# First four token tiles of a fused attention and two-layer-stack kernel: outputs written transposed in 32-column blocks, opening loads spread over two queues

**Trace summary.** How to read it: one execution, slowest core, us unless ns; L and a number is a source line. 1 busy time by engine, 2 the same in 40 slices (tenths; PEclk the granted TensorE clock), 3 DMA queues, 4 the chain that set the end, 5 groups by cost and what they waited for, 6 DMA issues and landing times.

```text
span 677.5 us, 14918 instructions
## 1 busy us (share of the span) xinstructions
PE 669.6 (99%) x5577; PEld 568.0 (84%) x5577; DVE 433.1 (64%) x764; ACT 279.3 (41%) x448; POOL 193.8 (29%) x179
## 2 busy tenths in 40 slices
PE   8989999999999999999999999999999999999998
PEld 6868888888888888888888888888899999999998
DVE  7598775454545555454644434467788888888873
ACT  3554444232333234233432234444445555555552
POOL 8663343043403342233303301000132333333310
PEclk9899999999999999999999999999999999999999
DMA  8535542133302440222203220130144444444431
GB/s 238 179 98 157 171 134 79 40 114 91 87 0 81 106 120 18 80 83 81 82 22 104 64 86 1 32 93 32 63 148 161 152 161 147 147 147 155 156 131 46
DMA packets 46345, 69.25 MB, mean 102 GB/s; under 512 B 4961, under 2 KB 35170, under 8 KB 46306
## 3 DMA queue, kind: packets, MB, share of 16 engines
q1 hardware_dynamic: 44448, 63.99, 30.8%
q10 hardware_dynamic: 1858, 4.72, 2.4%
HBM read 48.50 MB, written 20.19 MB: 101 GB/s over the span
## 4 chain that ended last, share of the span: by engine, by line
PE 95%; DVE 3%; issue 1%; DMA 0%; ACT 0%; ACTq 0%; DVEq 0%
PE ps L1052 18%; PE ps L1054 17%; PE ps L1053 17%; PE ps L1236 15%; PE ps L1280 10%; PE ps L1286 5%; PE ps L1047 2%; PE ps L1044 2%; PE ps L1043 2%; PE ps L1157 1%; PE ps L1088 1%; PE ps L1150 1%; PE ps L1077 1%; PE ps L1111 1%; PE ps L1067 1%
## 5 line engine op out<-in xcount | busy, mean ns | idle before, releaser
L883 DVE SCALAR_TENSOR_TENSOR ps<-ps,relus 128x512 f32<-128x512 f32 x96 | 67.0, 698 | 176.0 <-ACT relus L635 176.0
L635 ACT ACTIVATE relus<-ps 128x512 f32<-128x512 f32 x96 | 57.4, 598 | 240.4 <-PE ps L1054 232.2
L491 POOL TENSOR_TENSOR rkT<-rkT,decay 112x512 f32<-112x512 f32 x40 | 51.7, 1314 | 228.9 <-DMA rkT<-rk 228.8
L1052 PE MATMUL ps<-xT_hi,win_hi 128*128 128x512 f32 x270 | 105.0, 389 | 0.0
L1053 PE MATMUL ps<-xT_lo,win_hi 128*128 128x512 f32 x270 | 105.0, 389 | 0.0
L1054 PE MATMUL ps<-xT_hi,win_lo 128*128 128x512 f32 x270 | 105.0, 389 | 0.0
L1052 PE MATMUL ps<-g_hi,wout_hi 128*128 128x512 f32 x252 | 100.6, 399 | 2.0 <-DVE g_lo L887 2.0
L1054 PE MATMUL ps<-g_hi,wout_lo 128*128 128x512 f32 x252 | 98.2, 390 | 0.0
L1053 PE MATMUL ps<-g_lo,wout_hi 128*128 128x512 f32 x252 | 98.1, 389 | 0.0
L1236 PE MATMUL ps<-win_hi,xs 128*128 128x512 f32 x288 | 81.3, 391 | 0.0
L528 POOL TENSOR_TENSOR xs<-x2T,xs 128x384 fp32r<-128x384 f32 x24 | 24.4, 1018 | 165.4 <-ACT xs L680 165.4
(11 more groups left out here) (179 smaller groups left out, 1153.6 us busy)
## 6 DMA issues: line engine op xcount, KB each, us to landing
rkv<-tok SPq DMA_DIRECT2D x20, 576.0 KB, 5.0
ln_turned<-rkT SPq DMA_DIRECT2D x22, 512.0 KB, 2.6
rkT<-rk SPq DMA_DIRECT2D x44, 192.0 KB, 3.4
xT_hi<-ln_turned SPq DMA_DIRECT2D x44, 128.0 KB, 2.6
xT_lo<-ln_turned SPq DMA_DIRECT2D x44, 128.0 KB, 2.6
out<-rkv SPq DMA_DIRECT2D x24, 192.0 KB, 2.4
x_heads<-y_heads SPq DMA_DIRECT2D x40, 96.0 KB, 4.1
xT<-x_heads SPq DMA_DIRECT2D x20, 192.0 KB, 2.4
```

Source lines behind the costliest of these rows:

```text
L491: last = nc.gpsimd.tensor_tensor(mine, mine, decay[0:KR, a, :, HALF // 2:HALF // 2 + HALF].unsqueeze(2).to_broadcast([KR, PAIRS, 2, HALF]) ...
L635: nc.scalar.activation(relu, ps[:, HB0 + f % 2], ACT.Relu).then_inc(relu_done, 1)
L883: nc.vector.scalar_tensor_tensor(out=square, in0=square, scalar=0.0, in1=relu, op0=ALU.max, op1=ALU.mult).then_inc(square_done, 1)
L1052: nc.tensor.matmul(out_ap, w_hi, x_hi, start=first, stop=False)
```

**Timings so far.**

| what | before |
|---|---|
| median of 3 runs (lowest, highest) | 677.88 us (676.9, 679.94) |
| the profiled execution, its span | 679.26 us, 677.5 us |
| mean granted TensorE clock | 0.997 of full speed |
| TensorE busy | 669.6 us, 99% of the span |
| VectorE, ScalarE, GpSimd busy | 433.1, 279.3, 193.8 us |
| first `hidden(0, 0)` matmul starts | 34.74 us after the span's start |
| chain that ended last, TensorE's share | 95% |

**Reference program.**

```python
# r, k, v: (4, 8, 768, 48); w, u: (8, 48); all float32
for t in range(768):                                   # per batch and head
    cur = einsum('bhd,bhe->bhde', u * k[t], v[t])
    y[t] = einsum('bhd,bhde->bhe', r[t], state + cur)
    state = w[..., None] * state + einsum('bhd,bhe->bhde', k[t], v[t])
x = y as (3072, 384)                                   # tokens x (heads * 48)
h = maximum(x @ w_in, 0); x = (h * h) @ w_out          # 384 -> 2048 -> 384
h = x @ w_in2                                          # 384 -> 1024
solu = h * softmax(h)
out = (layer_norm(solu) * g_ln) @ w_out2               # 1024 -> 384
```

**Modification.** Four parts, all in the work on the first four tiles and at the start of block 0. (1) `early_outputs` uses 32 columns of v as the weights and the masked attention as the moving tile, so y comes out transposed in the layout of `xT_hi`; the copies of y and the transposes go. The 384 columns of y are twelve blocks of 32; every third block holds 16 columns of each of two heads, so its odd head's part is copied by ScalarE to a zeroed tile (`mixed`) and the even head's part is added by a further matmul. Sixteen matmuls a tile stand where eight and three transposes stood. (2) The tokens' rows, v and one half of the decays' column are loaded from ScalarE's queue; the other half of that column and the transposed r and k from SyncE's; the column's halves are the first on each queue. (3) Of tile 2's diagonal GpSimd writes one half. (4) The warm matmuls are re-dealt, the state updates of tiles 1 to 3 move behind `hidden(0, 0)`, and the sum and diagonal of tile 4 move from f = 1 to f = 2.

```diff
-WARM_FIRST = 6
-WARM, WARM_WAIT, WARM_FIRST_OUTPUT = 26, 3, 5
+WARM_FIRST, WARM, WARM_WAITS = 6, 12, (2, 4, 2, 2)
...
-            load_rows(0, 0)
+            sp.wait_ge(init_dve, 1)
+            sp.dma_start(w_col[HB:HB + D, 0, :], w_cols[1]).then_inc(ld_w, 16)
             sp.wait_ge(init_dve, 3)
             load_rk(0, 0)
-            load_rows(1, 1)
             sp.wait_ge(pool_ready, 1)
             load_rk(1, 1)
-            load_rows(2, 2)
             sp.wait_ge(pool_ready, 2)
-            load_v(0)
-            load_rk(2, 2)
-            load_rows(3, 3)
-            load_rk(3, 3)
-            for j in range(1, J):
-                load_v(j)
+            for j in range(2, J):
+                load_rk(j, j)
...
+            act.wait_ge(init_dve, 1)
+            act.dma_start(w_col[0:D, 0, :], w_cols[0]).then_inc(ld_w, 16)
...
+            early_rows(0)
             act.dma_start(u_all[0:1], u_row.partition_broadcast(1)).then_inc(ld_u, 16)
-            act.wait_ge(init_dve, 2)
-            for half in range(2):
-                act.dma_start(w_col[half * HB:half * HB + D, 0, :], w_cols[half]).then_inc(ld_w, 16)
+            early_rows(1)
+            early_rows(2)
+            early_v(0)
+            early_rows(3)
+            for j in range(1, J):
+                early_v(j)
...
-            def early_copy(j):
+            def mixed(j):
+                act.wait_ge(ld_v[j], 16)
+                if j == 0:
+                    act.wait_ge(mixed_zeroed, 1)
+                odd = rkv_of(j, j)[:, 2].rearrange("p (q n) -> p q n", n=2 * D)[:, :, D:D + BLOCK // 2]
+                nc.scalar.activation(early_mixed[j][:, :, BLOCK // 2:], odd, ACT.Copy).then_inc(mixed_ready, 1)
...
             def early_outputs(j):
-                a, bank = attn_of(j, j), banks_of(j, j)[0]
+                a, v = attn_of(j, j), rkv_of(j, j)[:, 2]
                 pe.wait_ge(ld_v[j], 16)
+                pe.wait_ge(mixed_ready, j + 1)
                 pe.wait_ge(masked, 2 * j + 2)
-                for h in range(H):
-                    last = nc.tensor.matmul(ps[:, bank, h * D:(h + 1) * D], a[h % 2][:, h // 2],
-                                            rkv_of(j, j)[:, 2, h * D:(h + 1) * D], start=True, stop=True)
+                for b in range(KT * BLOCKS):
+                    part, h = b % 3, 2 * (b // 3) + (b % 3 > 0)
+                    if part == 1:
+                        source = early_mixed[j][:, b // 3]
+                    else:
+                        source = v[:, b * BLOCK:(b + 1) * BLOCK]
+                    nc.tensor.matmul(to(b), source, a[h % 2][:, h // 2], start=b < BLOCKS, stop=part != 1,
+                                     skip_group_check=True)
+                for q in range(PAIRS):
+                    b = 3 * q + 1
+                    last = nc.tensor.matmul(to(b)[0:BLOCK // 2], v[:, b * BLOCK:b * BLOCK + BLOCK // 2], a[0][:, q],
+                                            start=False, stop=True, skip_group_check=True)
                 last.then_inc(early_y_done, 1)
...
             def block_of(g, attention, weights=False, last=False):
                 hidden(g, 0, weights)
+                if weights:
+                    for j in range(1, J):
+                        update_early(j)
...
-            warm(2, WARM_WAIT)
+            warm(2, WARM_WAITS[0])
             scores(1, 1)
-            warm(2, WARM_FIRST_OUTPUT)
+            warm(2, WARM_WAITS[1])
             early_outputs(0)
+            pe.wait_ge(k_decay_ready, 2)
             scores(2, 2)
-            warm(6, WARM_WAIT)
+            warm(6, WARM_WAITS[2])
             early_outputs(1)
-            pe.wait_ge(k_decay_ready, 2)
             scores(3, 3)
-            early_transposes(0)
+            warm(6, WARM_WAITS[3])
             update_early(0)
             early_outputs(2)
             early_outputs(3)
-            early_transposes(1)
-            update_early(1)
-            early_transposes(2)
-            update_early(2)
-            early_transposes(3)
-            update_early(3)
             block_of(0, True, True)
```

More of the change, by code:

```diff
@@ L170, in build @@
         early_k_decay = state_ahead[:].rearrange("p a (q n) -> p (a q) n", n=D)
-        early_y = [xT_flat[:, 640 + n * DM:640 + (n + 1) * DM] for n in range(2)]
+        early_mixed = [xT_flat[:, 640 + n * PAIRS * BLOCK:640 + (n + 1) * PAIRS * BLOCK].rearrange("p (q n) -> p q n", n=BLOCK)
+                       for n in range(J)]
         halves = attn[:].rearrange("p h n -> p (h n)")[:, 0:H * HALF].rearrange("p (a q n) -> p a q n", a=2, q=PAIRS)
@@ L210, in added_of, with early_bank @@
         def added_of(i, j):
-            return ps[:, (5, 6, 2, 4)[j], 0:PAIRS * D]
+            return ps[:, (6, 3, 7, 6)[j], 0:PAIRS * D]
+        def early_bank(j):
+            return (5, 1, 2, 4)[j]
         def added_by(chunk):
@@ L253, in build @@
         ruk_summed = sem("ruk_summed")
-        diag_ready = sem("diag_ready")
+        diag_ready, diag_low_ready = sem("diag_ready"), sem("diag_low_ready")
         scores_done = sem("scores_done")
@@ L259, in build @@
         att_done = sem("att_done")
-        early_y_done, early_xT_done = sem("early_y_done"), sem("early_xT_done")
+        early_y_done, mixed_ready = sem("early_y_done"), sem("mixed_ready")
+        mixed_zeroed = sem("mixed_zeroed")
         y_copied, y_stored, x_loaded = sem("y_copied"), sem("y_stored"), sem("x_loaded")
@@ L327, in load_rows @@
                 rows = tok[bass.ds(i, 1)].rearrange("a p (w n) -> (a p) w n", n=DM)
-                if early(i):
-                    sp.dma_start(mine[:, 0:2], rows[:, 0:2]).then_inc(ld_rkv[j], 16)
-                    return
                 sp.dma_start(mine, rows).then_inc(ld_rkv[j % 2], 16)
-            def load_v(j):
-                rows = tok[bass.ds(j, 1)].rearrange("a p n -> (a p) n")
-                sp.dma_start(rkv_of(j, j)[:, 2], rows[:, 2 * DM:]).then_inc(ld_v[j], 16)
-            load_rows(0, 0)
+            sp.wait_ge(init_dve, 1)
+            sp.dma_start(w_col[HB:HB + D, 0, :], w_cols[1]).then_inc(ld_w, 16)
             sp.wait_ge(init_dve, 3)
             load_rk(0, 0)
-            load_rows(1, 1)
             sp.wait_ge(pool_ready, 1)
             load_rk(1, 1)
-            load_rows(2, 2)
             sp.wait_ge(pool_ready, 2)
-            load_v(0)
-            load_rk(2, 2)
-            load_rows(3, 3)
-            load_rk(3, 3)
-            for j in range(1, J):
-                load_v(j)
+            for j in range(2, J):
+                load_rk(j, j)
             for n in range(RAW_SLOTS):
@@ L467, in diagonal @@
                 sums = ruk[:, j].rearrange("p (q a) -> p a q", a=2)
+                if j == 3:
+                    pool.wait_ge(early_y_done, 1)
                 for half in range(1):
@@ L470, in diagonal @@
                                             sums[:, half].unsqueeze(2).to_broadcast([P, PAIRS, C]), ALU.mult).then_inc(
-                                                diag_ready, 1)
+                                                diag_low_ready, 1)
             def decayed(i, j):
@@ L497, in prepare @@
                 products(i, j)
-            for j in range(J):
+            for j in range(3):
                 products(j, j)
+            nc.gpsimd.memset(xT_flat[:, 640:640 + J * PAIRS * BLOCK], 0.0).then_inc(mixed_zeroed, 1)
+            products(3, 3)
             decayed(0, 0)
-            pool.wait_ge(diag_ready, 2 * J - 2)
-            pool.wait_ge(early_y_done, 1)
+            diagonal(2)
             diagonal(3)
-            decayed(1, 1)
             pool.wait_ge(w1_hi_done, 1)
             nc.gpsimd.tensor_tensor(win_lo[:, 0:W1C], raw(0), f32(win_hi[:, 0:W1C]), ALU.subtract).then_inc(w1_lo_done, 1)
-            for j in range(2, J):
+            for j in range(1, J):
                 decayed(j, j)
@@ L560, in _, with early_rows, early_v @@
             act.sem_inc(x2_bank_free, KT)
-            act.dma_start(u_all[0:1], u_row.partition_broadcast(1)).then_inc(ld_u, 16)
-            act.wait_ge(init_dve, 2)
-            for half in range(2):
-                act.dma_start(w_col[half * HB:half * HB + D, 0, :], w_cols[half]).then_inc(ld_w, 16)
+            act.sem_inc(y_copied, J)
+            act.wait_ge(init_dve, 1)
+            act.dma_start(w_col[0:D, 0, :], w_cols[0]).then_inc(ld_w, 16)
+            def early_rows(j):
+                rows = tok[j:j + 1].rearrange("a p (w n) -> (a p) w n", n=DM)
+                act.dma_start(rkv_of(j, j)[:, 0:2], rows[:, 0:2]).then_inc(ld_rkv[j], 16)
+            def early_v(j):
+                rows = tok[j:j + 1].rearrange("a p n -> (a p) n")
+                act.dma_start(rkv_of(j, j)[:, 2], rows[:, 2 * DM:]).then_inc(ld_v[j], 16)
+            early_rows(0)
+            act.dma_start(u_all[0:1], u_row.partition_broadcast(1)).then_inc(ld_u, 16)
+            early_rows(1)
[4 more added lines that the diff above has]
+                early_v(j)
             act.wait_ge(u_spread, 1)
@@ L590, in diagonal @@
```

(77 more changed lines are left out.)

**Predicted.** The prediction took the first 35 us, ahead of a TensorE busy almost without a gap, as the bound; 2.2 + 2.9 + 0.3 - 0.8 - 0.4 = 4.2 us less gave 673.8 us, range 670.6 to 677.6 us.

**Outcome.** The kernel now needs 0.65% more time.

| what | before | changed |
|---|---|---|
| median of 20 runs each (lowest, highest) | 676.97 us (675.99, 681.14) | 681.40 us (677.64, 685.94) |
| ratio to before, 95% interval | | 1.0065 (1.0050 to 1.0079) |
| the profiled execution, its span | 679.26 us, 677.5 us | 678.46 us, 676.7 us |

The kernel became 0.65% slower. The profiled execution of the changed kernel is one of its fastest, 2.9 us under its median; the granted clock goes with part of that distance: it lies between 0.989 and 0.997 of full speed, and is 0.997 in the profiled one. The five runs at 0.997 took 679.5 us on average, the other fifteen 682.4 us.

What follows compares the result with a forecast made beforehand.

Steps and rivals of the forecast that it cites:

- the sum of what the opening saves: First 35 us, ahead of a busy TensorE: 2.2 + 2.9 + 0.3 - 0.8 - 0.4 = 4.2 us less.
- the moved updates: State updates of tiles 1 to 3, moved behind the opening: claimed to cost TensorE the same later.
- two transposes: Opening's four groups of transposes go: 0.90 us for one, about 0.55 for others, in sum some 2.9 us saved.
- The scores: Start of the scores in the opening: claimed to begin near 10.9 us instead of 13.06.
- VectorE's decay chain: Opening: decay column lands about 1.0 us sooner, last doublings finish before GpSimd's products, another 1.2 us; 2.2 in the sum.
- The sixteen output matmuls: Opening's new outputs, 128 columns each: about 2.1 us a tile against 1.88, together 0.8 us more.
- The step that failed: First 35 us: moving the first stack product earlier, less returning TensorE work or waits behind it, comes off the whole time.
- The way to the other side: Granted clock falls earlier, before the scores; half speed through roughly 18 us costs some 9 us; slower by over 0.5%: 0.07.
- The suspected backlog of weight splits on VectorE: Block 0: VectorE's backlog of weight splits may take back some of the gain; no size given.

**Why the prediction was wrong.**

Forecast was 673.8 us against 677.9 before, as the sum of what the opening saves; measured were 681.4 us against 677.0, slower than before by 0.65%. Two causes of about equal size stand between: with the first removed the ratio to before went from 1.0065 to 0.9990, with the second removed as well to 0.9927, where the forecast was 0.994.

**The main cause is the loop over blocks 1 to 3, whose code the change doesn't touch but moves.** The new opening puts 71 more TensorE instructions ahead of it, and at its new place the loop's instructions are loaded again in every pass: 16 instruction packets between 188 and 330 us where the kernel before has none, and TensorE idle for 1.74 and 1.93 us at the loop's two returns. With the loop moved on by 185 empty instructions, and nothing else changed, the changed kernel took 677.05 us instead of 681.40; with 71 empty instructions ahead of the loop the kernel before took 683.25 us instead of 677.34. At a granted clock of 1.000 alone, that second pair is 681.4 us (two runs) against 677.2 (16 runs). So the place costs 4.4 us in the changed kernel and 4.2 in the kernel before, of which 3.7 and 4.1 us are the idle time at the two returns; the clock can fall behind that idle time too, as one trace showed (0.50 from 186 to 189 us).

That the place decides is shown; why it does is not. One reading fits every place tried. At 256 instructions a packet, the distance at which the changed kernel's loop ran well again, the 1,695 instructions of the loop fill 6.6 packets. With the 3 instructions that the program has ahead of the block, the loop spans the instructions 2,332 to 4,026 of the stream before and 2,403 to 4,097 after: seven packets before, eight after, and seven are kept from pass to pass where eight are not. But it reaches into the eighth by two instructions only, so the reading hangs on where the count starts. The Trainium skill (Runtime: NRT & Kernel Launch, section Instruction fetch mechanics) gives TensorE 128 KiB for instructions, filled in blocks of 16 KiB, and says that a taken branch whose target is outside the current window of two blocks stalls for a load. The packets of 16 KB and the idle time at the changed kernel's returns agree with that; the kernel before does not, for it goes back over more than six packets without a load or a stall.

**The second cause is a wait that the sum did not have, and the clock behind it.** In the changed kernel block 0 needs the decayed keys of tile 4 from GpSimd 5.8 us after its first product. GpSimd's chain ended at 35.74 us before, while TensorE came at 39.0; it ended at 35.76 after, while TensorE was there at 35.3. So the chain was off the path by 3.3 us (2.1 us in an execution of the kernel before's opening at full clock, 35.12 against 37.23 us), and the head start used that up. The wait is 0.7 us in the changed kernel's trace, 1.7 us with the loop in its place, and 3.7 us in both traces with more warm matmuls. In the trace with 3.7 us and the loop in its place, the clock stood at 0.73 and 0.79 of full speed in the windows behind it. With the loop in its place, GpSimd's order alone took the kernel from 677.05 us (before in that session 677.34) to 674.40 us (before 678.23), and the granted clock from 0.992 to 0.997 to 1.000 in every run. Of this the clock may be the larger part: a mean of 0.995 in place of 1.000 is up to 3.4 us of 677 (an estimate), where that trace's wait is 1.7 us. The two were not tested apart.

**That the sum of the opening came out near its total is partly luck.** The forecast gain was 4.2 us; the first product came 5.3 us sooner, of which the moved updates took back 1.2. But 1.8 us of the 5.3 came from the one profile of the kernel before, most of it from its clock of 0.66 between 30 and 35 us: at full clock its first product starts at 32.97 us and not at 34.74. The prediction's rows, two transposes at 0.87 and 0.90 us among them, held that stretch; at full clock all take 0.51 to 0.55 us. With both later losses removed the kernel measured 674.4 us, 3.8 us under the kernel before in the same session; by the runs at a clock of 1.000 alone, 674.2 us (six) against 677.2 (nine), it is 3.0 us.

The terms were off in both directions. The scores began at 10.5 us, forecast 10.9, but by another way: VectorE's decay chain ended 4.6 us sooner (6.5 us instead of 11.1) where 2.2 were priced, and VectorE then idled 2.53 us until ScalarE had the other half of the decays. The sixteen output matmuls were priced at 2.1 us a tile by eight with 64-column weights; the first tile's took 1.0 us (17.33 to 18.34 us), half that. What this gave was lost again to idle gaps between 9.3 and 23.1 us, which the forecast, with TensorE at work throughout, did not have: 1.25, 0.54, 0.52, 0.34 and 1.48 us.

**The step that failed** is the first: that what moves the first product earlier, less what returns as work or waits behind it, comes off the whole time, with the waits behind it priced at nothing. It held neither for the next engine in line, which was as late as ever, nor for the loop, whose cost depends on its place and which the sum did not have at all: the loop alone turned a kernel as fast as before (677.05 us) into a slower one.

The way to the other side that the prediction named was a clock falling in the opening because of fewer warm matmuls, for some 9 us and an end near 683 us. The measured 681.4 us came near that number, but for the most part not by that way. The clock did fall in the opening of the changed kernel's profiled execution, behind the wait of 1.48 us, for at most 1.7 us. With fifteen more warm matmuls there it no longer fell in the opening, and the time stayed at 681.7 us, because TensorE then waited 3.7 us for GpSimd and idled 3.9 us at the loop's returns, with a lower clock behind both. With the loop in its place and GpSimd's work reordered the clock was 1.000 though TensorE idled 3.1 us in the opening. The suspected backlog of weight splits on VectorE was not the loss either: TensorE's waits for VectorE's low parts in block 0 fell from 2.0 to 1.2 us.

**What to carry to other kernels.**

Before trusting a gain in straight code ahead of a long loop, look at the instruction packets inside the loop in both traces: if they appear where there were none, the loop has moved to a bad place, and empty instructions where the engine has slack test that (185 here). When an opening is shortened, list for each other engine the time at which its first result is needed and its slack there (here 3.3 us on GpSimd, and 2.1 at full clock), for the gain ends where the smallest slack does. Look at the granted clock of the stretch that a sum is read from: here most of 1.8 us of the apparent head start was one low stretch in the profile before. A wait on TensorE may cost more than its length, since the clock can fall behind it.

**What the runs showed of the hardware.**

A loop of 1,695 TensorE instructions ran without a single instruction packet between 188 and 330 us, within its second and third pass, and with about eight a pass when it stood 71 instructions further on; this cost 4.4 us in one kernel and 5.9 us in the other (4.2 us at equal clock), of 677 us.

TensorE's clock fell to 1.2 GHz behind waits of 1.48, 1.74 and 3.7 us in four traces, and behind 2.19 us at a return of the loop. It did not behind 3.1 us in a fifth trace or behind the five other idle returns of the loop (1.7 to 2.3 us), and in the kernel before it fell after TensorE had been busy for 17 us.

Sixteen float32 matmuls with weights of 32 or 16 columns, whose results go to four groups of 32 partitions in turn, took 1.0 us, as long as eight with 64 columns (14.74 to 15.76 us in the kernel before). The Trainium skill (TensorEngine Tiling (Array Packing), section Key Properties) says that different tiles of the array can load weights and multiply in parallel. The 1.0 us agrees with that, but no run here separates it from other reasons.

Of 22 runs of the kernel before, 17 had a granted clock of 0.999 or 1.000; of the 20 of the changed kernel none was above 0.997. A single profiled execution showed 0.997 for both, so the clocks of the timed runs have to be read beside the trace.
